# The routed tile of a fused attention and mixture kernel: the transposes of the next rows and of the second hidden half are placed inside the output product

**Profile.** One profiled execution on the slowest core, in us unless ns is written; L12 is line 12 of the kernel. 1 busy time (PEld: TensorE's weight loads), 2 busy tenths in 40 slices (PEclk: granted clock), 3 DMA queues, 4 the chain that ended last, 5 costly groups with the idle time before them and its releaser, 6 DMA issues.

```text
span 938.4 us, 13766 instructions
## 1 busy us (share of the span) xinstructions
PE 854.9 (91%) x4576; PEld 724.3 (77%) x4577; DVE 341.2 (36%) x778; ACT 266.6 (28%) x563; POOL 206.0 (22%) x204
## 2 busy tenths in 40 slices
PE   5988869999999999999999999999930999999996
PEld 3555549999898998989999898999930777777775
DVE  6465642222222222222222222222260525354860
ACT  3676761101011110111111011111120535455761
POOL 4454586004022040050050050000054000011010
PEclk9999988999999999999999999999965899999999
DMA  9535565102002002002000040000008526255741
GB/s 220 100 81 115 146 221 186 52 1 89 0 0 89 0 0 89 0 3 86 0 0 0 0 150 29 0 1 1 1 17 309 175 83 213 89 177 199 255 156 43
DMA packets 80131, 79.24 MB, mean 84 GB/s; under 512 B 53278, under 2 KB 53278, under 8 KB 80096
## 3 DMA queue, kind: packets, MB, share of 16 engines
q1 hardware_dynamic: 75408, 67.74, 23.7%
q0 software_dynamic: 2240, 6.58, 1.8%
q10 hardware_dynamic: 2448, 4.49, 1.7%
HBM read 66.94 MB, written 12.65 MB: 85 GB/s over the span
## 4 chain that ended last, share of the span: by engine, by line
PE 80%; ACT 4%; DMA 4%; issue 3%; DVE 3%; POOL 2%; SPq 2%; ACTq 1%; POOLq 0%; DVEq 0%
PE ps L1169 29%; PE ps L1181 28%; PE ps L1275 8%; PE ps L1265 6%; DMA qk<-in_k_dram 2%; PE ps L1071 2%; ACT w_hi L697 2%; PE ps L1254 2%; PE ps L1055 2%; POOL sorted_x L580 1%; ACT hs L715 1%; PE ps L1095 1%; PE ps L1081 1%; PE ps L1213 1%; DMA sorted_x<-y,slot 1%
## 5 line engine op out<-in xcount | busy, mean ns | idle before, releaser
L667 ACT ACTIVATE ht_hi<-ps 128x384 fp32r<-128x384 f32 x128 | 63.0, 492 | 456.0 <-PE ps L1169 456.0
L1169 PE MATMUL ps<-xt_hi,w_hi 128*128 (+1 forms) x512 | 173.1, 338 | 4.2 <-DVEq L923 4.2
L1169 PE MATMUL ps<-xt_hi,w_lo 128*128 (+1 forms) x512 | 172.8, 338 | 0.0
L1169 PE MATMUL ps<-xt_lo,w_hi 128*128 (+1 forms) x512 | 172.8, 337 | 0.0
L1181 PE MATMUL ps<-w_hi,ht_hi 128*128 128x512 f32 x384 | 150.9, 393 | 0.0
L1181 PE MATMUL ps<-w_lo,ht_hi 128*128 128x512 f32 x384 | 150.4, 392 | 0.0
L1181 PE MATMUL ps<-w_hi,ht_lo 128*128 128x512 f32 x384 | 149.4, 389 | 0.0
L939 DVE SCALAR_TENSOR_TENSOR ht_lo<-ps,ht_hi 128x384 fp32r<-128x384 f32 x128 | 71.4, 558 | 201.6 <-ACT ht_hi L667 201.6
L946 DVE SCALAR_TENSOR_TENSOR y<-ps,pn,y 128x512 f32 x96 | 72.1, 751 | 196.3 <-PE ps L1181 196.3
L1169 PEld LDWEIGHTS ps<-xt_hi,w_hi 128*128 128x128 f32 x512 | 97.2, 190 | 5.7 <-issue 4.5
L1169 PEld LDWEIGHTS ps<-xt_lo,w_hi 128*128 128x128 f32 x512 | 97.1, 190 | 1.1
(11 more groups left out here) (147 smaller groups left out, 1049.0 us busy)
## 6 DMA issues: line engine op xcount, KB each, us to landing
raw<-in_moe_w_dram SPq DMA_DIRECT2D x48, 1024.0 KB, 6.2
sorted_x<-fill SPq DMA_DIRECT2D x20, 258.0 KB, 4.0
xs<-sorted_x ACTq DMA_DIRECT2D x17, 258.0 KB, 2.6
qk<-in_k_dram SPq DMA_DIRECT2D x16, 192.0 KB, 3.4
qk<-in_q_dram SPq DMA_DIRECT2D x16, 192.0 KB, 3.8
v_own<-in_v_dram SPq DMA_DIRECT2D x16, 192.0 KB, 2.9
v_near<-in_v_dram SPq DMA_DIRECT2D x16, 120.0 KB, 2.7
v_near<-in_v_dram SPq DMA_DIRECT2D x16, 40.0 KB, 2.8
```

The source lines that it names most:

```text
L667: a_.activation(ht_hi[:, f, :], ps[:, f % 2, 0:CH], ACT.Relu).then_inc(h_hi, 1)
L1169: last = t_.matmul(ps[:, f % 2, 0:CH], w[hf][:, d, fc], x[:, xc], start=(d == 0 and z == 0), stop=(d == DT - 1 and z == 2))
```

**Starting point.**

- time, median of 3 runs (lowest to highest): 936.85 us (934.53 to 938.12)
- the profiled execution's own time: 940.05 us
- its span: 938.4 us
- PE busy over the span: 854.9 us (91%)
- PE busy from 820 to 840 us (inside the routed stage): 19.75 of 20 us, granted clock 1.00
- PE busy from 860 to 880 us (tiles that split weights): 18.54 of 20 us, granted clock 1.00
- routed tiles (output writes of L588): 15

**Computes.**

```
D, E, F = 512, 8, 1024
e_idx = np.argmax(x @ w_gate, axis=1)
...
for e in range(E):
    mask = e_idx == e
    h = np.maximum(x[mask] @ w1[e], 0.0)
    ye = h @ w2[e]
    out[mask] = gate_w[mask, None] * eom[mask, e, None] * ye
```

**Modification.** ACT splits the fourth weight part (`parts[3]`) ahead of the relu of the second hidden half and no longer behind the loading of rows. DVE handles the rows' metadata ahead of the third weight part, and takes the third and fourth part together ahead of the next rows' lo part. PE starts the output product right behind the hidden units: the next rows are turned behind its group 0, the second hidden half behind its group 1.

```diff
@@ ACT, tile(s, parts)
             hidden_hi_r(s, 0)
+            for part in parts[3:4]:
+                part()
             hidden_relu(s, 1)
             turn_tile(s + 1)
             hidden_hi_r(s, 1)
             load_rows(s + 2)
-            for part in parts[3:]:
+            for part in parts[4:]:
                 part()
@@ DVE, tile(s, parts)
             hidden_lo(s, 0)
-            for part in parts[2:3]:
-                part()
-            turn_tile(s + 1)
             dve.wait_ge(meta_kept, s + 1)
             v_.tensor_copy(meta_mid[:, :].bitcast(I32), meta_next[:, :].bitcast(I32)).then_inc(meta_passed, 1)
             dve.wait_ge(meta_passed, s + 1)
             keep_meta(s + 1)
+            for part in parts[2:4]:
+                part()
+            turn_tile(s + 1)
             hidden_lo(s, 1)
...
-            for part in parts[3:]:
+            for part in parts[4:]:
                 part()
@@ PE, tile(s, _)
-                turn_tile(s + 1)
-                turn_hidden(s, 1)
                 wait_apart(pe, wr_lo, PARTS * (e + 1))
                 for f in range(2 * FT):
+                    if f == 1:
+                        turn_tile(s + 1)
+                    if f == 2:
+                        turn_hidden(s, 1)
                     if f % FT == 0:
                         pe.wait_ge(hr_lo, s * 2 + f // FT + 1)
```

**Estimate beforehand.** PE was taken to set the end of the routed stage. From 936.85 us, plus 2 for new waits outweighing the old, less 1 for moved weight parts, came about 938 us, 8 times in 10 between 933.5 and 942.

**Effect.** Run time stayed within half a per cent, up by 0.21%.

The changed kernel takes 938.1 us (median of 22 runs), the kernel before 936.51 us in as many runs beside it: a ratio of 1.0021, 95% interval 1.0012 to 1.0030, so 1.1 to 2.8 us slower. The profiled execution after has a span of 935.4 us, shorter than the 938.4 us of before, against the medians. That difference lies ahead of the change: the first turn of routed rows starts at 721.29 us after and at 725.29 us before. So both traces are read from that turn on. From it to the start of the last output matmul there are 206.61 us after (721.29 to 927.90) and 205.51 us before (725.29 to 930.80): 1.1 us more.

The account below looks back on a forecast made before the run.

Parts of the forecast that it names:

- The old wait: Routed tiles, PE ahead of turning the second hidden half: waits for its relu about 0.47 us a tile, 7 us over 15.
- The new waits: Output product, groups 0 and 4: PE waits for DVE's lo parts, about 0.3 us each, about 0.6 us a tile.
- the half microsecond or so: Stretch of one-tile experts, where ACT is tight: moved weight parts may give this back; entered in the sum as 1 us.
- three times 0.13: Per routed tile, 0.47 us of waiting becomes about 0.6: 0.13 us added, 2 us in 15 tiles.
- The strongest way to the other side: Output product: both lo parts arrive in time or a short wait disappears in queued weight loads; about 930 us; faster: 0.10.

**Why the prediction was right, and where a term was off.**

The forecast was 938 us against 936.85, no change of over half a per cent; 938.1 us was measured, 0.21% (0.12 to 0.30%) slower than before. The main cause: in every routed tile TensorE no longer waits for the relu of the second hidden half, but now waits twice for VectorE's lo part, ahead of the first and of the fifth group of the output product, and the two new waits cost as much as the old one and slightly more: 0.59 us for 0.52 in a plain tile, one that splits no weights.

- The old wait was put at 0.47 us a tile. With both turns placed so that neither the old nor a new wait appeared, a plain tile took 12.45 us instead of 12.97: the old wait was worth 0.52 us.
- The new waits were put at 0.3 us each. The tile with both took 13.04 us; with the wait ahead of the first group removed it took 12.77, with both removed 12.45. So they cost 0.27 and 0.32 us, 0.59 together. 0.59 for 0.52 is 0.07 us a plain tile.
- Tiles that split weights lost more, 0.16 us (13.80 to 13.96). There ScalarE is still in a weight part when the first half has been turned, and the lo part comes 0.15 us later after its turn (2.16 us from the turn to the first load of the output product, 810.01 to 812.17, against 2.01 in a plain tile). The forecast had taken one figure for all tiles.
- The term that was wrong is the half microsecond or so that the moved weight parts were to give back, about 1 us in the sum. Three single-tile experts in a row, where the gain was expected, took 42.85 us after the change and 42.33 before. Moved alone, with TensorE's order as before, the parts cost 0.8 us (interval -0.3 to 2.0, so not told apart from nothing). The move does pay there against the new order of TensorE: with that order alone the three took 43.96 us, since ScalarE reached the fourth weight part later (by 1.03 us in the first of them) and the next expert had to wait for it. That the new order delays this start the forecast had left out: by itself it costs 1.63 us in these three tiles and not three times 0.13, and the moved parts take 1.1 us of that back. Without the term the sum would have been about 939 us.
- From the first matmul of the second tile to that of the last, the 13 tiles add 1.44 us: 0.43 in seven plain ones, 0.49 in three that split weights, 0.52 in the three single ones. The last tile, to its last output matmul, adds 0.17.
- That the sum lands within 0.1 us of the measured median is in part luck. The new order cost less than forecast in a plain tile (0.07 us against 0.13) and more in the three single-tile experts (0.52 us added, where three times 0.13 less the 1 us give 0.6 taken away), and the forecast started from 936.85 us where the kernel before took 936.51 beside the changed one. Against that start the change costs 1.6 us; forecast was 1.
- The strongest way to the other side, that the lo parts arrive in time and the whole 7 us come back, is what the kernel does whose turn of the next rows stays ahead of the output product and whose second half is turned behind the first group: 5.6 us faster (2.8 to 8.4), 7.05 us in its profiled stage. It was not this change.
- That breaking up the matmuls with turns costs something in itself is ruled out: that kernel changes between matmuls and turns as often as the changed one and is faster than the kernel before, and a turn costs 0.44 us among matmuls and 0.44 us next to another turn.

**What to carry to other kernels.**

Moving work out of a wait pays only by what the next wait leaves: before moving a turn, add up the chain that the next matmuls need (turn, hi part, lo part: 1.96 us here) and the work that covers it (1.82 us here). The next rows' turn needs nothing that the tile itself makes, so it belongs where a lo part is still on its way, and the hidden half has to be turned early enough that the groups behind it cover its chain; count what stands ahead of the lo part on the vector engine too; one expectation here failed on the 0.57 us by which other work in that queue held the lo part up.

**What the runs showed that was not expected.**

- The waits view of TensorE fell from 7.9 to 5.1 us while the stage became 1.1 us longer. Matmul rows last 0.40 us at a pace of 0.23 us, so short stalls vanish; the weight loads' idle time (11.4 us ended by the lo part) and the starts show them. (The Trainium skill, page "Perfetto Trace Analysis", section "Tensor Engine Instruction (MATMUL, LD_WEIGHTS)", says that TensorE's end times are estimates from the size of the instruction and an SBUF delay. The overlap of these rows agrees.)
- A wait that holds a weight load back costs the matmuls 0.28 us where 0.45 us of idle load shows: the next load follows 0.11 us behind it (797.76 to 797.87) where the pace is 0.23, so part of the delay is caught up.
- Between the lo part that frees the next expert's start and TensorE's first weight load there were 1.9 us that no row explains (1.94 and 1.97 us in two traces); which of the engine's control instructions take them stays open.
- The first routed tile became about 0.5 us shorter in the trace after (17.72 to 17.21 us from its turn to the second tile's first matmul), and that is not the change. In both traces TensorE had been idle for 29 us ahead of that turn and began at a granted clock of 0.50 (1.2 GHz), with matmuls 0.43 us apart; at 1.00 (2.4 GHz) they are 0.23 us apart. That pace begins 7.32 us behind the turn before (at 732.61) and 6.03 us behind it after (at 727.32), three matmuls earlier. From the turn of the rows to the turn of the first hidden half, where both kernels do the same work, it is 8.94 us before (725.29 to 734.23) and 8.35 after (721.29 to 729.64), so 0.6 us comes from the clock. The kernel whose rows are turned ahead and whose second half is turned behind the second group has the early rise too (8.33 us); the other four take 8.86 to 8.99. What decides when the clock rises, no run isolates. The first 10 us of the stage, before and after (length; busy us of PE, PEld, DVE, ACT and POOL with their instructions; granted clock; DMA share and GB/s):

```profile
725.29:735.29 10.00, 8.59 (x29) 6.73 (x30) 3.13 (x4) 4.57 (x6) 0.00 (x0) 0.64 0.14 30
721.29:731.29 10.00, 8.58 (x32) 6.73 (x32) 3.51 (x5) 5.13 (x7) 0.00 (x0) 0.70 0.10 30
```
